# First tiles transposed ahead of the second query masks, and the last window's chain placed ahead of the up steps in the tail

## The diff under test

In a slot, the transposes of step first are placed ahead of product_q 1. DVE's addition to the state leaves step s and becomes a step of its own, sum: sum 0 stands right after s 0; sum 1 is done in the next slot, after l0. DVE's sum of squares leaves step square and becomes a step lengths, after l1. In the tail, the whole recurrence of window 11 stands ahead of all up steps of window 10; window 9's last down steps are spread through it. No instruction is added or removed, and no buffer or semaphore.

```diff
             def r(step, o):
-                if w > 0 and not (step == "s" and w == NW - 1):
+                if w > 0 and not (step in ("s", "sum") and w == NW - 1):
                     rec(step, w - 1, 1 - p, o)
...
             both("l0")
+            if w > 1:
+                rec("sum", w - 2, p, 1)
             r("u0", 0)
             moe("weigh", m - 1, 0)
             n("square")
             down(m - 1, 1, 0, 1)
             both("l1")
+            n("lengths")
             r("u0", 1)
...
             r("s", 0)
+            r("sum", 0)
+            n("first", 0)
+            n("first", 1)
             down(m, 0, 2, 3)
             pre("product_q", w, p, 1)
             r("s", 1)
-            n("first", 0)
-            n("first", 1)
...
             for o in range(2):
                 rec("u0", NW - 1, 1, o)
+            for o in range(2):
                 for f in range(2 * o, 2 * o + 2):
                     moe("down", m - 1, 1, f)
+                rec("au_a", NW - 1, 1, o)
+                rec("au_b", NW - 1, 1, o)
             moe("weigh", m - 1, 1)
             for o in range(2):
-                rec("au_a", NW - 1, 1, o)
-                moe("up", m, o, 0)
-                rec("au_b", NW - 1, 1, o)
-                moe("up", m, o, 1)
-                moe("low", m, o)
-            rec("u2", NW - 1, 1, 0)
-            moe("up", m, 2, 0)
-            rec("u2", NW - 1, 1, 1)
+                rec("u2", NW - 1, 1, o)
             for o in range(2):
                 rec("y", NW - 1, 1, o)
-            moe("up", m, 2, 1)
-            moe("low", m, 2)
-            for part in range(2):
-                moe("up", m, 3, part)
-            moe("low", m, 3)
+            for f in range(KH):
+                for part in range(2):
+                    moe("up", m, f, part)
+                moe("low", m, f)
...
-                    if step == "s":
+                    if step == "sum":
                         dve.wait_ge(ds_rdy, 2 * w + o + 1)
...
-                    if step == "square":
+                    if step == "lengths":
                         dve.wait_ge(ksq_done, w + 1)
```

More of the change, by code:

```diff
@@ L279, in slot @@
             r("s", 1)
-            n("first", 0)
-            n("first", 1)
         def run(lev, rec, pre, moe):
-            for step, which in (("square", None), ("norm", None), ("unit", 0), ("unit", 1),
+            for step, which in (("square", None), ("lengths", None), ("norm", None), ("unit", 0), ("unit", 1),
                                 ("turn", 0), ("turn", 1), ("product", 0), ("product", 1),
```

## The program it belongs to

```python
for t in range(S):                                   # attention, per head; k_n is k normalised
    y[t] = q[t] @ state
    state += b[t] * outer(k_n[t], v[t] - state.T @ k_n[t])
out += p[:, e:e+1] * (relu(x @ w1[e]) @ w2[e])       # four experts, width 1024
return (sigmoid(x @ w_gate) * (x @ w_val)) @ w_out   # gated layer
```

## Baseline

| what | value |
|---|---|
| median of 3 runs | 1719.73 us (1716.4 to 1721.63) |
| profiled execution, own time | 1712.86 us |
| its span, first to last instruction | 1711.1 us |
| PE busy | 1642.4 us, 96% |
| DVE, ACT, POOL busy | 654.5, 436.8, 279.9 us |
| mean granted PE clock | 0.968 |

### Profiler output for the unedited kernel

One profiled execution on the slowest core, in us unless ns is written; L12 is line 12 of the kernel. 1 busy time (PEld: TensorE's weight loads), 2 busy tenths in 40 slices (PEclk: granted clock), 3 DMA queues, 4 the chain that ended last, 5 costly groups with the idle time before them and its releaser, 6 DMA issues. The chain is left out here.

```text
span 1711.1 us, 36213 instructions
## 1 busy us (share of the span) xinstructions
PE 1642.4 (96%) x15206; PEld 1464.8 (86%) x15206; DVE 654.5 (38%) x1193; ACT 436.8 (26%) x852; POOL 279.9 (16%) x404
## 2 busy tenths in 40 slices
PE   5999999999997999999999999999989999999999
PEld 4788888888886999999999999999978888888887
DVE  5777667776642332222222222222253222222221
ACT  3333333333332212211121111111143222222222
POOL 4654444444410210300003000000000000000000
PEclk9889889888899999999999999999999999999999
DMA  6335434333217523112211111211031000000000
GB/s 137 64 85 131 96 89 107 88 89 89 58 57 240 185 99 123 37 38 74 111 38 50 62 37 65 74 38 37 0 105 34 20 17 3 19 0 18 0 19 19
DMA packets 171736, 113.31 MB, mean 66 GB/s; under 512 B 82224, under 2 KB 151216, under 8 KB 171600
## 3 DMA queue, kind: packets, MB, share of 16 engines
q1 hardware_dynamic: 171600, 111.33, 22.2%
HBM read 92.43 MB, written 18.87 MB: 65 GB/s over the span
## 5 line engine op out<-in xcount | busy, mean ns | idle before, releaser
L1171 DVE SCALAR_TENSOR_TENSOR hl<-ebank,hh 128x512 fp32r<-128x512 f32 x168 | 116.4, 693 | 497.1 <-ACT hh L1134 497.1
L1134 ACT ACTIVATE hh<-ebank 128x512 fp32r<-128x512 f32 x168 | 100.7, 599 | 577.5 <-PE ebank L1202 577.5
L1202 PE MATMUL ebank<-w2h,hh 128*128 128x384 f32 x672 | 226.3, 337 | 0.0
L1200 PE MATMUL ebank<-w2l,hh 128*128 128x384 f32 x672 | 226.1, 336 | 0.0
L1201 PE MATMUL ebank<-w2h,hl 128*128 128x384 f32 x672 | 225.5, 336 | 0.0
L1200 PEld LDWEIGHTS ebank<-w2l,hh 128*128 128x128 f32 x672 | 126.2, 188 | 6.5
L1201 PEld LDWEIGHTS ebank<-w2h,hl 128*128 128x128 f32 x672 | 126.2, 188 | 6.1
L1396 DVE TENSOR_TENSOR prod<-gbank,gate 128x512 f32<-128x512 f32 x72 | 49.7, 690 | 208.4 <-ACT gate L1343 208.4
L1202 PEld LDWEIGHTS ebank<-w2h,hh 128*128 128x128 f32 x672 | 126.1, 188 | 0.0
L1321 POOL COPY stage<-acc 128x1536 f32 (+1 forms) x5 | 7.4, 1475 | 600.7 <-POOLq L1060 323.6
L1200 PE MATMUL ebank<-room,w1h 128*128 128x512 f32 x252 | 98.6, 391 | 4.3 <-DVE w1l L1158 4.3
(11 more groups left out here) (173 smaller groups left out, 3341.6 us busy)
## 6 DMA issues: line engine op xcount, KB each, us to landing
room<-x_hi SPq DMA_DIRECT2D x12, 768.0 KB, 4.3
room<-x_lo SPq DMA_DIRECT2D x12, 768.0 KB, 5.8
xh<-x_hi SPq DMA_DIRECT2D x12, 768.0 KB, 4.3
xl<-x_lo SPq DMA_DIRECT2D x12, 768.0 KB, 5.9
brep<-in_beta SPq DMA_DIRECT2D x24, 256.0 KB, 5.7
k_raw<-in_k SPq DMA_DIRECT2D x12, 384.0 KB, 4.0
v_raw<-in_v SPq DMA_DIRECT2D x12, 384.0 KB, 6.3
q<-in_q SPq DMA_DIRECT2D x12, 384.0 KB, 6.1
```

The costliest lines, as they stand in the source:

```text
L1134: nc.scalar.activation(hs[i][0][:, :], bank[i][:, :], ACT.Relu).then_inc(hh_done, 1)
L1171: nc.vector.scalar_tensor_tensor(out=hs[i][1][:, :], in0=bank[i][:, :], scalar=0.0, in1=hs[i][0][:, :].bitcast(F32), op0=ALU.max, op1=ALU. ...
L1200: mm(dst, stat[0], mov[1], start=first, stop=False)
L1202: return mm(dst, stat[0], mov[0], start=False, stop=last)
```

## Forecast, written ahead of the run

PE was taken to set the pace in slots 1 to 11, slowed by pauses ahead of l0 and half clock. Terms -21.6 - 44 + 2 - 4.7 = -68 gave 1645 from 1712.86; 1646 was taken, range 1634 to 1676 with rivals.

## Timing with the edit

The edit saved 3.7% of the run time.

The changed kernel takes 1657.5 us, median of 4 runs (1654.86 to 1658.15), beside 1720.68 for the kernel before in the same job. The ratio is 0.9629, with a 95% interval of 0.9599 to 0.9658: 63 us less. Its profiled execution took 1657.13 us with a span of 1655.3, that is 55.7 less than the profiled execution before.

The account below looks back on a forecast made before the run.

Parts of the forecast that it names:

- main case: Pauses ahead of l0 go, the clock stays full, the tail shortens: 1646 us, own range 1634 to 1660, chance 72%.
- Transposes ahead: Slot starts: DVE's transposes fit its idle time before the second masks, so l0 follows s without pause: -21.6 us.
- Rival (d): Slot starts: POOL's XY is late, so transposes come no sooner and the second masks are blocked; no chance of its own.
- The clock: Slots 1 to 11: without the pause no fall; 102 us at half clock times 0.43 gives -44 us, bounds 38 and 47.
- DVE's stretch: Second masks to l4: DVE is through about when PE reaches l4; 0.2 us per slot at l4, +2 us.
- Loads: Slots: up steps want xs sooner, with about 1 us of cover left; cost 0.
- The tail: Behind the slots: up matmuls and a wait for xs leave window 11's chain; -4.7 us, bounds -3 and -5.5.
- the pause alone doesn't decide: Tail: a stretch with a 2.23 us pause holds full clock, so what runs beside the pause decides.
- The two baselines: Profiled 1712.86 lies 6.9 below the runs' median; if runs differ by their falls, without falls they meet at the lower figure.
- Rival (a): Around l0: the clock still falls everywhere, since the stretch holds much small-matmul work; 1689 us, chance 9%.

Follow-up runs that it names:

- fill_pause: Kernel before, with 10 dense matmuls (15 small ones in slots 1 and 2) of unread result ahead of l0 on TensorE: 1684.39 us, ratio 0.9796.
- sums_back: Changed kernel with sum 1 right behind s 1 and lengths right behind square again; transposes and sum 0 stay ahead: 1664.97 us, ratio 0.968.
- tail_only: Kernel before with only the tail of the changed kernel: 1709.89 us, median of 8, ratio 0.9931.
- slots_only: Changed kernel with the tail of the kernel before: 1672.59 us, ratio 0.9723.
- wait_masks: Changed kernel with a wait added: from slot 3 on, l0 also waits for the second query masks: 1683.64 us, ratio 0.9795.
- early_split: Changed kernel with 6.3 of 9.8 us of GpSimd's splitting of the first expert's weights moved from slot 1 to slot 0: 1655.16 us, ratio 0.9619.
- fill_early: Changed kernel with 14 and 19 small matmuls of unread result between the halves of l0 in slots 1 and 2: 1653.89 us; repeated, 1655.21 us.

## Afterwards

### Why the prediction was right, and where not

The forecast was 1646, in a range of 1634 to 1676; measured were 1657.5. The main case held, but the gain in the profiled execution, from which the sum was worked out, was 56 us and not 68; that the medians differ by 63 owes something to the higher median before. The upper end given for the main case, 1660, doesn't follow from its terms: 1712.86 - 21.6 - 38 + 7.7 - 4.7 is 1656. The parts one by one:

- **Transposes ahead.** Right for nine boundaries of eleven. The step that failed is the sentence "POOL's XY must be there by 416.26; the trace had both transposes run without a wait". It took the boundary into slot 10 for all of them, and there the transposes stood 2.8 us later than they would. Into slots 1 and 2 POOL was late, since Ah came late in slot 0 (POOL waited 1.91 us for it, until 47.79) and the weights were split in slot 1. Rival (d) named exactly this, and I gave it no chance and no price of its own. By l4 of slot 2 the profiled execution had won 3.3 us (107.54 against 110.83), where two pauses and two full falls were counted, 1.8 + 2.0 + 8.9 = 12.7. These 9.4 us are most of the 12 by which the profiled execution missed its 1645. The short pauses without a releaser at the levels of slots 3, 5, 7 and 10, 2.4 us together, are the next part.
- **The clock.** Right in cause (fill_pause) and in price. Over 26 runs of the kernel before, a straight line through the time against the us at half clock, 2 x (1 - mean clock) x time, has a slope of 0.40 us per us; I had 0.43 from two slots. The Trainium skill's whole share ("TensorE: Matmul & The Clock Gate", section "Terms"), 0.5 on the trn2 clock's two levels, is too much here.
- **DVE's stretch.** 0.2 us per slot at l4 was allowed; in slots 4, 6 to 9 and 11, l0 to l4 takes 11.55 to 11.74 us against the 11.5 forecast, and slots 4 and 6 to 9 take 34.9 to 35.2 against 35.0. In slots 3, 5 and 10 it takes 12.3 to 13.1, only in part for the pauses named above. That this rested on the two moved steps, sum 1 and lengths, is what sums_back shows.
- **Loads.** No wait for xs in the slots: the 1 us of cover held.
- **The tail.** 4.7 was forecast and 5.5 seen between the two traces. For the medians it was mis-sized: 9 us by tail_only, 15 by slots_only. The working knew the old tail only at full clock and so priced its pauses, not what the clock does behind them. What was called "the pause alone doesn't decide" of the tail's pause of 2.23 us held for that one execution.
- **The two baselines.** The guess that the falls go with the spread is borne out: these 26 runs lie between 1713.8 and 1731.4 us, the slower the lower their clock (0.967 to 0.956), the changed kernel's nine between 1654.9 and 1659.4. The profiled execution before, 1712.86 at 0.968, is below them all. Hence 63 us between the medians and 56 between the profiled executions.
- **Rival (a)** fell: with the pause filled, the traced falls went (fill_pause). What it leaned on, that the Trainium skill ("TensorE: Matmul & The Clock Gate", section "HAM oscillation") warns only of longer pauses, doesn't hold for this kernel: falls followed pauses of 1.98 us in the kernel before, and of 1 us in wait_masks.

### What to carry to other kernels

Where TensorE is the bound, a pause in front of small matmuls costs itself and, in most places here though not in all, half the clock for 3.5 to 13.5 us after it: 2 us of pause cost some 6 on average. Look for falls in the granted clock, go back to the pause ahead of each, and fill it, with work moved or even with matmuls that nobody reads. When a step is moved ahead in a queue, check its inputs at every place where it occurs, the first rounds above all, and not at one typical round.

### What the runs showed of the hardware

- A pause of about 1 us can be followed by a fall to half clock, while the same pause in a neighbouring slot is not (wait_masks). Nor does a longer pause always bring one: none followed 1.72 us in slot 3 of early_split or the old tail's 2.23 us in the kernel before, while the same wait of 2.25 us in slots_only had 17.5 us at half clock behind it. In the traces, ten dense matmuls in the pause left no fall (fill_pause), and neither did 14 or 19 small ones (fill_early).
- The clock stays down for 3.5, 7, 10.5 or even 17.5 us (slots_only, 452.5 to 470) with PE busy all the while: being busy at half clock does not bring it back at once.
- Runs of the same program differ by 1% along with their clock: 1731 us at a mean clock of 0.956, 1715 at 0.967.
